# A mixture-of-experts kernel: the second most chosen expert moved to the last place, and the first blocks re-timed

## The edit

Four things are edited. (1) Besides the most chosen expert in the first place, the second most chosen of the first 1024 tokens changes places with the one that stands last; the tables that translate place to expert are computed for two exchanges instead of one. (2) The loads of the expert in the second place wait until the rows of the third block have landed, instead of for the last scatters. (3) GpSimd issues the scatters of tiles 5 to 7 ahead of the loads of the first expert's last two quarters, not behind them, and ScalarE copies one transposed tile ahead of the wait for the scatters. (4) TensorE does 6 and 8 transposes without use before and between the steps that lead to the first block.

```diff
--- before.py
+++ after.py
@@ -183,13 +183,14 @@
         idx8 = mem("r_idx8", C_, U32)
         oh = mem("r_onehot", [P, 2, CH, NE], F32)
         slot_of = mem("r_slot", C_, F32)
-        count01, top01, at_0, id_f = (nmul[:, x, :] for x in range(CH))
+        count01, top01, at_p, at_q = (nmul[:, x, :] for x in range(CH))
+        f_tmp = noisy[:, 0, :]
         idx01 = idx8[:, 0, :]
         f_pair = mem("f_expert_base", [P, 2], F32)
         m_of, base_0 = f_pair[:, 0:1], f_pair[:, 1:2]
-        is_m = mem("f_is_first", [P, NE], F32)
         id_step = mem("f_step", [P, NE], F32)
-        swap = mem("f_swap", [P, NE], F32)
+        id_f = mem("f_order", [P, NE], F32)
+        q_of = mem("f_expert_last", [P, 4], F32)
         tab_k = mem("f_tab_k", [P, NE], I32)
         tab_f = mem("f_tab_f", [P, NE], I32)
         tab_first = mem("f_tab_row", [P, 2], I32)
@@ -207,10 +208,9 @@
         mem, _ = region(T_AT + 2 * KC * BANK * 4, T_AT + 3 * KC * BANK * 4)
         xin = mem("x_rows", [P, DM], F32)
         cnt = mem("r_count", [P, NE], F32)
-        cnt_m = mem("r_count_m", [P, NE], F32)
+        placed = mem("r_placed", [P, NE, NE], F32)
+        by_place = mem("r_by_place", [P, NE, NE], F32)
         cnt_p = mem("r_count_p", [P, NE], F32)
-        swap_d = mem("r_swap_d", [P, 4], F32)
-        drow_m = mem("r_done_row_m", [P, NE], F32)
         drow_e = mem("r_done_row_e", [P, NE], F32)
         cnt_up = mem("r_count_up", [P, NE], F32)
         cnti = mem("r_count_i", [P, NE], I32)
@@ -563,7 +563,7 @@
                     sp.wait_ge(s_h_ready, NCH * NF)
                 elif e == 1:
                     sp.wait_ge(s_end_done, CH)
-                    sp.wait_ge(s_end_scattered, 16 * 2 * (NT - END))
+                    sp.wait_ge(s_x_loaded, 16 * 3)
                 else:
                     if e == 2:
                         sp.wait_ge(s_routed, 1)
@@ -735,6 +735,7 @@
                 at = order_of(pool, e)
                 if e == 1:
                     pool.wait_ge(s_end_done, CH)
+                    pool.wait_ge(s_x_loaded, 16 * 3)
                 else:
                     if e == 2:
                         pool.wait_ge(s_routed, 1)
@@ -763,10 +764,12 @@
             pool.wait_ge(s_first_known, 1)
             first_at = order_of(pool, 0)
             pool.wait_ge(s_h_ready, NCH * NF)
+            glue(NCH * NF - 1)
+            for t in range(CH + 1, END):
+                scatter(t)
             expert_hi(0, 2, first_at)
             expert_hi(0, 3, first_at)
-            glue(NCH * NF - 1)
-            for t in range(CH + 1, NT):
+            for t in range(END, NT):
                 scatter(t)
             for e in range(1, NE):
                 expert_weights(e)
@@ -959,10 +962,10 @@
 
             end_copy(2)
             softplus(NPH - 2)
+            r_copy(END + 2)
             act.wait_ge(s_first_known, 1)
             act.wait_ge(s_scattered, 16 * 2 * END)
             load_rows(0)
-            r_copy(END + 2)
             r_copy(END + 3)
             b_xhi(0)
             load_rows(1)
@@ -1151,17 +1154,25 @@
                 link(dve.max(out=top01, in_=count01))
                 link(dve.max_index(out=idx01, in_max=top01, in_values=count01))
                 link(dve.tensor_copy(m_of, idx01[:, 0:1]))
-                dve.tensor_scalar(is_m[:], ids, m_of, None, ALU.is_equal)
-                dve.tensor_scalar(at_0, ids, 0.0, None, ALU.is_equal)
+                link(dve.tensor_copy(q_of[:, 0:1], idx01[:, 1:2]))
+                m2, is_0, q, d = (q_of[:, x:x + 1] for x in range(4))
                 dve.tensor_scalar(base_0, m_of, float(CAP), None, ALU.mult)
                 dve.tensor_scalar(tab_first[:, 0:1], m_of, float(CAP), None, ALU.mult)
-                link(dve.tensor_scalar(tab_first[:, 1:2], m_of, float(CAP), float(P), ALU.mult, ALU.add))
-                link(dve.tensor_tensor(swap[:], at_0, is_m[:], ALU.subtract))
-                link(dve.scalar_tensor_tensor(out=id_f, in0=swap[:], scalar=m_of, in1=ids, op0=ALU.mult,
-                                              op1=ALU.add))
-                dve.tensor_scalar(tab_k[:], id_f, float(KC), None, ALU.mult)
+                dve.tensor_scalar(tab_first[:, 1:2], m_of, float(CAP), float(P), ALU.mult, ALU.add)
+                dve.tensor_scalar(at_p, ids, 0.0, m_of, ALU.is_equal, ALU.mult)
+                dve.tensor_scalar(is_0, m2, 0.0, None, ALU.is_equal)
+                link(dve.scalar_tensor_tensor(out=at_q, in0=ids, scalar=m_of, in1=ids, op0=ALU.is_equal, op1=ALU.mult))
+                dve.scalar_tensor_tensor(out=q, in0=is_0, scalar=m_of, in1=m2, op0=ALU.mult, op1=ALU.add)
+                link(dve.tensor_tensor(f_tmp, at_p, at_q, ALU.subtract))
+                link(dve.tensor_tensor(id_f[:], ids, f_tmp, ALU.add))
+                link(dve.tensor_tensor(d, m2, id_f[:, NE - 1:NE], ALU.subtract))
+                dve.tensor_scalar(at_p, ids, float(NE - 1), d, ALU.is_equal, ALU.mult)
+                link(dve.tensor_scalar(at_q, ids, q, d, ALU.is_equal, ALU.mult))
+                link(dve.tensor_tensor(f_tmp, at_p, at_q, ALU.subtract))
+                link(dve.tensor_tensor(id_f[:], id_f[:], f_tmp, ALU.add))
+                dve.tensor_scalar(tab_k[:], id_f[:], float(KC), None, ALU.mult)
                 dve.tensor_tensor(id_step[:, 0:NE - 1], id_f[:, 1:NE], id_f[:, 0:NE - 1], ALU.subtract)
-                dve.tensor_scalar(tab_f[:], id_f, float(FC), None, ALU.mult).then_inc(s_first_known, 1)
+                dve.tensor_scalar(tab_f[:], id_f[:], float(FC), None, ALU.mult).then_inc(s_first_known, 1)
 
             for ch in range(NCH):
                 for f in range(NF):
@@ -1239,11 +1250,11 @@
             dve.memset(sums[:], 0.0)
             dve.wait_ge(s_counted, 1)
             link(dve.tensor_copy(cnt[:], ps_a[:, 0:NE]))
-            link(dve.tensor_tensor(cnt_m[:], cnt[:], is_m[:], ALU.mult))
-            link(dve.tensor_reduce(swap_d[:, 0:1], cnt_m[:], AX_X, ALU.add))
-            link(dve.tensor_tensor(swap_d[:, 1:2], swap_d[:, 0:1], cnt[:, 0:1], ALU.subtract))
-            link(dve.scalar_tensor_tensor(out=cnt_p[:], in0=swap[:], scalar=swap_d[:, 1:2], in1=cnt[:], op0=ALU.mult,
-                                          op1=ALU.add))
+            SQ = [P, NE, NE]
+            link(dve.tensor_tensor(placed[:], id_f[:, :, None].broadcast_to(SQ),
+                                   iota_e[:, 0:1, :].broadcast_to(SQ), ALU.is_equal))
+            link(dve.tensor_tensor(by_place[:], placed[:], cnt[:, None, :].broadcast_to(SQ), ALU.mult))
+            link(dve.tensor_reduce(cnt_p[:], by_place[:], AX_X, ALU.add))
             link(dve.tensor_scalar(cnt_up[:], cnt_p[:], float(P - 1), None, ALU.add))
             link(dve.tensor_copy(cnti[:], cnt_up[:]))
             link(dve.tensor_scalar(cntb[:], cnti[:], P.bit_length() - 1, None, ALU.logical_shift_right))
@@ -1278,10 +1289,8 @@
             M_ = [P, 2 * NT, NE]
             flat_e = expert_of[:].rearrange("p k t -> p (k t)")
             link(dve.tensor_scalar(drow[:], sums[:, 3, NE - 1:2 * NE - 1], float(P), None, ALU.mult))
-            link(dve.tensor_tensor(drow_m[:], drow[:], is_m[:], ALU.mult))
-            link(dve.tensor_reduce(swap_d[:, 2:3], drow_m[:], AX_X, ALU.add))
-            link(dve.scalar_tensor_tensor(out=drow_e[:], in0=swap[:], scalar=swap_d[:, 2:3], in1=drow[:], op0=ALU.mult,
-                                          op1=ALU.add))
+            link(dve.tensor_tensor(by_place[:], placed[:], drow[:, :, None].broadcast_to(SQ), ALU.mult))
+            link(dve.tensor_reduce(drow_e[:], by_place[:].rearrange("p a e -> p e a"), AX_X, ALU.add))
             link(dve.tensor_tensor(match[:], iota_e[:, 0:1, :].broadcast_to(M_), flat_e[:, :, None].broadcast_to(M_),
                                    ALU.is_equal))
             link(dve.tensor_tensor(match[:], match[:], drow_e[:, None, :].broadcast_to(M_), ALU.mult))
@@ -1552,6 +1561,11 @@
             layer2_end(3, tiles[2:])
             r_logits(END + 2)
             ranks(NPH - 2)
+
+            def idle(n):
+                for x in range(n):
+                    pe.transpose(ps_s[:, 0:P], ident[:], ident[:])
+
             def b_xT(b):
                 pe.wait_ge(s_x_loaded, 16 * (b + 1))
                 wait(pe, s_bx_lo, b)
@@ -1617,10 +1631,12 @@
                 b_h(b, need, at)
                 rest_of_block(b, need, at)
 
+            idle(6)
             r_T(END + 3)
             pe.wait_ge(s_rt_copied, END + 3)
             b_xT(0)
             r_logits(END + 3)
+            idle(8)
             b_h(0, 1, 0, (0,))
             ranks(NPH - 1)
             counts()
```

## The computation

```python
def _moe2_ref(x, w_gate, w_noise, noise, w1, w2):      # x: 1536 tokens x 512
    N, D = x.shape
    E = w_gate.shape[1]                                # 8 experts, w1 512x1024, w2 1024x512
    noise_scale = np.log1p(np.exp(x @ w_noise))
    noisy_logits = x @ w_gate + noise_scale * noise
    top2 = np.argpartition(-noisy_logits, 2, axis=1)[:, :2]
    ...                                                # top2_w: softmax of the two logits
    for e in range(E):
        for k in range(2):
            mask = top2[:, k] == e
            h = np.maximum(x[mask] @ w1[e], 0.0)
            out[mask] += top2_w[mask, k, None] * (h @ w2[e])
```

## Baseline

| | us |
|---|---|
| median of 3 runs | 943.96 (943.35 to 944.27) |
| the profiled execution, its own time | 943.18 |
| its span in the trace | 941.5 |
| TensorE busy | 893.0 (95%) |
| granted clock, mean | 0.976 |
| granted clock from 565 to 570 us | 0.51 |
| granted clock from 590 to 600 us | 0.83 |
| TensorE's longest wait from 535 to 915 us: third block's rows | 4.3 |
| one block on TensorE (first-layer starts 613.11 and 625.51) | 12.4 |
| GpSimd released to load for place 2, 3, 4 (first layer of the last block of place 0, 1, 2 done) | 655.81, 717.74, 754.93 |
| the same for place 5 and 6 (it did not wait, and was busy until then) | 788.66, 818.40 |
| the same for place 7 | 854.07 |
| the `y_low` gathers released by the store of the last block but one | 901.01 |

### Its profile

The page is one execution under the profiler, slowest core; times in us unless marked ns, Lnnn a source line. Parts: engine busy times, 40 slices in busy tenths (PEclk is TensorE's granted clock), DMA queues, the critical chain, the costliest instruction groups (busy, mean ns, idle before and its releaser), DMA issues.

```text
span 941.5 us, 13015 instructions
## 1 busy us (share of the span) xinstructions
PE 893.0 (95%) x4150; PEld 704.4 (75%) x4151; DVE 369.8 (39%) x655; ACT 341.9 (36%) x515; POOL 354.6 (38%) x260
## 2 busy tenths in 40 slices
PE   7999999999999999999999989899999999999960
PEld 5667777677668888888888878688888888888850
DVE  5676767686712233233323348222111222222234
ACT  3455555565444344434433441122222222222210
POOL 2113333310116722124422344620622656765555
PEclk9899999999999999999999998999999999999985
DMA  4235444422119899971100086811915789896658
GB/s 102 73 93 141 125 125 124 117 65 45 44 26 284 264 348 348 348 238 45 45 1 1 27 311 231 294 67 57 355 67 194 252 302 344 265 325 230 210 163 277
DMA packets 161169, 164.10 MB, mean 174 GB/s; under 512 B 47876, under 2 KB 117092, under 8 KB 161128
## 3 DMA queue, kind: packets, MB, share of 16 engines
q1 hardware_dynamic: 132856, 96.27, 33.5%
q0 software_dynamic: 19424, 52.43, 17.4%
q10 hardware_dynamic: 8848, 14.88, 4.6%
HBM read 108.35 MB, written 51.95 MB: 170 GB/s over the span
## 4 chain that ended last, share of the span: by engine, by line
PE 87%; DVE 4%; POOL 3%; DMA 2%; issue 2%; ACT 1%; POOLq 0%; ACTq 0%; DVEq 0%
PE ps_scores L1572 15%; PE ps_po L1596 15%; PE ps_po L1386 13%; PE ps_scores L1374 7%; PE ps_ab L1437 4%; PE ps_ab L1435 4%; PE ps_ab L1436 4%; PE ps_scores L1446 4%; PE ps_scores L1448 4%; PE ps_scores L1447 4%; PE ps_scores L1358 4%; PE ps_scores L1581 3%; PE ps_ab L1341 2%; POOL y_low L782 1%; PE ps_po L1559 1%
## 5 line engine op out<-in xcount | busy, mean ns | idle before, releaser
L635 POOL TENSOR_TENSOR w_lo<-w_raw,w_hi 128x2048 fp32r<-128x2048 f32 (+1 forms) x44 | 166.7, 3789 | 160.4 <-DMA w_raw<-in_moe_w_dram 43.9
L1386 PE MATMUL ps_po<-probs,v_sums 128*128 128x258 f32 (+1 forms) x384 | 140.9, 490 | 1.6 <-ACT o_sums L842 1.6
L690 POOL TENSOR_TENSOR h_gate<-h_quad,h_over 128x512 f32<-128x512 f32 x48 | 61.8, 1287 | 155.7 <-ACT h_quad L871 155.3
L1033 DVE TENSOR_REDUCE row_max<-ps_scores 128x1 f32<-128x768 f32 x96 | 91.4, 956 | 68.8 <-PE ps_scores L1358 68.4
L1386 PEld LDWEIGHTS ps_po<-probs,v_sums 128*128 128x128 f32 x384 | 67.4, 191 | 60.1 <-issue 54.9
L830 ACT ACTIVATE probs<-ps_scores 128x768 f32<-128x768 f32 x96 | 77.7, 809 | 82.4 <-PE ps_scores L1374 82.4
L1201 DVE TENSOR_SCALAR h_relu<-ps_scores 128x512 f32<-128x512 f32 x27 | 18.7, 691 | 225.3 <-PE ps_scores L1572 225.2
L669 POOL TENSOR_TENSOR X_T<-o_sums,row_rinv 64x512 f32<-64x512 f32 (+1 forms) x32 | 35.3, 1122 | 144.3 <-DMA row_rinv<-rr_dram 144.2
L1596 PE MATMUL ps_po<-w_hi,h_T_hi 128*128 (+1 forms) x216 | 87.6, 406 | 0.0
L1572 PE MATMUL ps_scores<-w_hi,x_T_hi 128*128 (+1 forms) x216 | 85.3, 395 | 0.0
L1572 PE MATMUL ps_scores<-w_hi,x_T_lo 128*128 (+1 forms) x216 | 85.1, 394 | 0.0
(11 more groups left out here) (212 smaller groups left out, 1522.1 us busy)
## 6 DMA issues: line engine op xcount, KB each, us to landing
w_raw<-in_moe_w_dram SPq DMA_DIRECT2D x32, 1024.0 KB, 7.2
w_hi<-in_moe_w_dram POOLq DMA_DIRECT2D x30, 1024.0 KB, 7.4
rows_dram<-zero_row SPq DMA_DIRECT2D x1, 26624.0 KB, 81.4
done_dram<-zero_row SPq DMA_DIRECT2D x1, 7936.0 KB, 104.0
x_rows<-rows_dram ACTq DMA_DIRECT2D x29, 256.0 KB, 4.1
done_dram<-y_rows ACTq DMA_DIRECT2D x27, 256.0 KB, 3.3
w_hi<-in_moe_w_in_dram POOLq DMA_DIRECT2D x8, 512.0 KB, 5.3
w_raw<-in_moe_w_in_dram SPq DMA_DIRECT2D x8, 512.0 KB, 3.9
```

The source lines that it names most:

```text
L635: return pool.tensor_tensor(w_lo[:, slot, bass.ds(at, n)], w_raw[:, slot, bass.ds(at, n)], w_hi[:, slot, bass.ds(at, n)].bitcast(F32), ALU ...
L1033: dve.reduce_max(mx[:, h % 2, t:t + 1], s_bank(s), AX_X).then_inc(s_max_made, 1)
L1386: ins = pe.matmul(ps_po[:, at:end], VS[:, n % 2, c, :], Pf[:, g % 3, at:end], start=(c == 0), stop=(c == QT - 1))
```

## Measured

Run time went up by 0.55%.

The changed kernel took 948.25 us (median; 947.46 to 949.85), the kernel before 943.65 us beside it: 1.0055 times as long, with a 95% interval of 1.0042 to 1.0068. So it became slower by 4.6 us; the forecast was 942.6 us, and the time lies above its range.

The account below looks back on a forecast made before the run. Where the change acts, TensorE was taken to set the time, 12.4 us per block, so idle time and slow clock between blocks count. Terms -7.9, +10.1 and -3.4 sum to -1.2 us, 942.8 us; predicted 942.6, range 939.0 to 946.5.

Parts of the forecast that it names:

- 7.9 us gained at the start of the blocks: From the first block to the third: less slow clock and no TensorE wait for the third block's rows, 7.9 us gained.
- 10.1 us lost to one stall in the middle: At block 8's second layer: a 7.6 us stall for the third expert's weights plus 2.5 us of slow clock.
- 3.4 us gained at the end: After the last blocks: low gathers done early with five blocks last, high gathers start about 3.4 us sooner.
- the 2.5 us of the forecast: Behind the stall at block 8: the clock stays low for some microseconds, costing 2.5 us.
- the wait of 4.3 us for the third block's rows: Before the third block: TensorE's 4.3 us wait goes away because the second expert's weights now wait.
- 4.3 + 1.2 = 5.5: At the third block: 4.3 us of TensorE's wait removed, and about 1.2 us of slow clock after it.
- the 2.4 that the forecast gave: First block: added transposes and earlier row copy keep the clock up, VectorE's second-layer weights still release it; about 2.4 us gained.
- strongest way to the slower side: Stalled weights arrive later as the fourth expert's load overlaps them, and the start gives only 5 us: 947 us; slower 0.20.

## Looking back

### Why the prediction was wrong

The prediction's three terms were 7.9 us gained at the start of the blocks, 10.1 us lost to one stall in the middle, and 3.4 us gained at the end. They add up to 1.2 us gained, or 942.8 us, and it settled on 942.6. The kernel took 948.25 us against 943.65 us. Between marks in the two traces (the last `h_gate`, the start of the third block's first layer, the last store, the end), 1.9 us were gained at the start of the blocks, 9.0 lost in the middle and 4.0 gained at the end, and 1.1 us were lost ahead of all three.

**The main cause of the slower time is the stall that was forecast.** The exchange moves the expert with one block from the last place to the second. The third expert's weights go into the first one's buffer, so their load starts when TensorE has finished the first layer of the first expert's last block, and it takes 33 us (655.06 to 688.3 us). After that release TensorE has only 26.4 us of work that doesn't need them: it was ready for the third expert's first second layer at 681.5 us. It waited 7.1 us, and then ran this second layer at the lower clock in 7.09 us instead of 5.49. The first layer of the same block had waited 0.2 us too, for the quarter that was split at 674.2 us. The forecast stall and slow clock were 10.1 us, measured are 9.0. With this expert's `w_raw` loads and splits left out the wait was gone and the kernel took 939.7 us, 8.6 us less than the changed kernel and below the 943.6 us of the kernel before. The exchange alone, without parts 2 to 4 of the change (its re-timing: the later loads of the second expert, the scatters ahead of the `w_hi` loads with the earlier copy, the transposes), took 950.8 against 943.5 us: its end, 3.0 us shorter, doesn't pay for its stretch of blocks, 10.1 us longer.

The slow clock behind the stall is the least certain part of this term. After waits of 7.1, 6.8 and 7.0 us the same second layer took 7.09 us (the whole change), 8.26 (the exchange alone) and 8.60 (the whole change with two loads put back, told below), so it cost 1.6 to 3.1 us; the 2.5 us of the forecast lie inside.

**The end: right.** The last store is followed by the gathers at once, since the first twelve were done while the last expert worked. Forecast 3.4 us, measured 4.0: from the last store to the end 30.2 us became 26.2. From the issue of the last store until GpSimd turned to the last twelve gathers it took 2.1 us (919.60 to 921.72) instead of 5.6 (911.35 to 916.91), which are the 3.4 us of the forecast; where the rest comes from is not shown.

**The step that failed is the first one, the 7.9 us at the start of the blocks.** Of them 1.9 us came, and with the 1.1 us lost ahead of them the third block's first layer started only 0.7 us sooner (599.98 instead of 600.71 us). One part of it was right: the wait of 4.3 us for the third block's rows went away as forecast once the second expert's weights were loaded behind them. But the prediction had no term for the move of the first expert's last two `w_hi` loads (1 MB each) behind the scatters. They made another transfer late: the first block's rows, 256 KB, issued at 561.65 us while both loads, issued from 555.70 us on, and a `w_raw` load of 1 MB were still running. The rows took 7.2 us to land, where the kernel before needed 2.7, and TensorE waited 4.7 us. The granted clock was 0.50, the lower of its two levels, from 570 to 575 us. Six of the added transposes ran ahead of the wait and did not keep the clock up; the other eight stood behind it and took 1.79 us at the lower clock.

With the two loads put back ahead of the scatters the rows landed in 2.7 us and the whole change took 945.0 us; from the last `h_gate` to the third block it gained 5.0 us on the kernel before (49.9 instead of 54.9), as the clock still fell behind a wait of 1.5 us. With the old order of experts as well the kernel took 936.4 us, and the third block started at 593.42 us: 7.3 us earlier than before, against the 7.9 us forecast. So the moved loads are most of what was missing, but not all, and the near match hides two smaller errors. From the first block's second layer to the third block's first layer 5.8 us were gained, where the forecast had 4.3 + 1.2 = 5.5. Up to the first block's second layer 1.5 us were gained (575.24 instead of 576.73 us) and not the 2.4 that the forecast gave to a clock kept up by the transposes and the earlier copy. And the transposes had next to no part in it: without the 14 of them the clock fell again, but the first block's second layer started 29.6 us after the last `h_gate` either way, and the third block 0.2 us later. VectorE's splits released that layer, as the prediction itself had said beside the 2.4 us. What brought the 1.5 us is not shown; no run moved the copy alone.

On the sharing, the Trainium skill, "DMA: Bandwidth & Descriptors", section "Issuing engines are not separate DMA queues", says that transfers started by ScalarE, SyncE or GpSimd all run on the same 16 DMA engines and interleave there. The trace agrees: the rows were issued by ScalarE, the `w_hi` loads by GpSimd, and while the rows were on their way the DMA share was 1.09 (before 0.59). Read with the diff, that rule was a reason to look at what the moved loads would overlap.

On the clock, the Trainium skill, "TensorE: Matmul & The Clock Gate", Part 1, says that TensorE's clock runs at 1.2 GHz when it has been idle and at 2.4 GHz when busy. This case agrees: the clock was 0.50 from 685 to 690 us, when TensorE came back from its wait of 7.1 us, and 1.00 once the next blocks ran.

**A smaller step was missed altogether.** Computing two exchanges instead of one lengthens a chain of small VectorE instructions inside the dense network, from 11 to 19: it began at 526.19 us before and 526.08 after, and let the next `h_clamped`, an instruction of the dense network, start at 528.91 us instead of 527.58. TensorE waited 1.1 us for that, before 0.2:

```profile
527.58 0.68 DVE L1089 TENSOR_SCALAR h_clamped<-ps_ab 128x512 f32<-128x512 f32 x1
```

```profile
528.91 0.68 DVE L1092 TENSOR_SCALAR h_clamped<-ps_ab 128x512 f32<-128x512 f32 x1
```

The wait is 1.1 us in all four traces with two exchanges and 0.2 us in all four with one, so this step costs 0.9 us. The end of the dense network, 1.1 us later in the two traces, is a looser measure: even among the four kernels with one exchange it ranges over 1.8 us. The prediction has no term for this chain.

Of the strongest way to the slower side that the prediction named, 947 us by a stall that grows and a start that gives only 5 us, one half came true: the start gave even less, but the third expert's load did not grow (33.2 us, before 33.8).

What stays open: parts 2 to 4 of the change alone took 942.4 us and the kernel before 943.5 us, which can't be told apart by their interval.

### What to carry to other kernels

With two weight buffers, an expert's load must be hidden behind the work of the one before it. Here a load takes 33 us, and a one-block expert in the second place left 26.4 us from the release of the buffer to the need: its successor starved. One block more (12.4 us) would leave 38.8 us, an estimate from these numbers, and no trace shows a wait behind the expert with two blocks. A one-block expert is safe at the very end, as it has no successor; other places were not run. Before moving a bulk load, list every small transfer that TensorE waits for in the stretch it moves into, not only the deadline of the bulk load itself. Moving two loads of 1 MB later cost 3.3 us (with the new order) and 6.0 us (with the old one) through 256 KB of rows.

### What the runs showed of the hardware that was not expected

- A 256 KB load of rows took 2.7 us at a DMA share of 0.59 over its transfer, and 7.2 us with three loads of 1 MB under way at a share of 1.09.
- Two nearly equal gaps on TensorE had different ends. With parts 2 to 4 of the change, the old order and the two `w_hi` loads first, TensorE waited 1.3 us for the first block's rows and the clock stayed at 1.00; in the whole change with the same loads first it waited 1.5 us, the clock was 0.69 from 565 to 570 us, and the first half-layer took 3.94 instead of 2.8 us. Both had the same transposes ahead of the gap. No run shows why, so how much such transposes protect is not settled; in the one pair that differs in them alone they were worth 0.2 us to the third block.
- After almost the same wait of about 7 us, the same 24 matmuls took 7.09, 8.26 and 8.60 us in three kernels: what a gap costs in slow clock varied by a factor of two.
